# Routing points, banks, list table and load order changed in a linear attention kernel with two expert layers

## The edit

The points of a routing move: points 0 and 1 of routing n + 2 stand near the end of expert n, the others of routing n + 1 in expert n as before. The transposes write to `turned` (two hidden banks and one ring bank), so the output of the expert before is evicted while the next one has begun. The table of the list is made by 24 small operations on 16-bit numbers in place of one large one on 32-bit numbers. The products of the points have 128 columns of weights (zeros beside the eight experts). The first gather is waited for by tile, and products up by part. Five output rows stand ahead of the last logits. Part of routing 0 (constants, the best expert of the first 21 token columns) is done before the last logits. Loads of w_in, w_out and w_outT are split among the queues of SyncE and ScalarE and issued in another order.

```diff
-BESIDE = [0, KT * ST + 2] + [1, 4] * (ROUNDS - 2) + [1, 5] + [3, 3, 8]
+POINT_AT = (53, 54, 11, 12, 16, 17, 22, 23, 27, 28, 33, 37, 40, 47)
-ROWS_FIRST = 12
+ROWS_FIRST = (3, 2, 7)
...
 SCALAR_EARLY = order("""
-    log0 Xa0 Xb0 T0 log1 Xc0 Xa1 KV0 Xb1 log2 Xc1 Xa2 Y0 T1 KV1 Xb2 log3 Xc2 log4 T2 Xa3 Y1 KV2 Xb3 Xc3
+    log0 wi0 Xa0 Xb0 T0 log1 Xc0 Xa1 KV0 Xb1 log2 Xc1 woT0 Xa2 Y0 T1 KV1 Xb2 log3 Xc2 log4 wo0 T2 Xa3 Y1
...
+        turned = (h_ps[:, 0, :], h_ps[:, 1, :], ring[:, 0, :])
...
 # SyncE queue
-            load_wi(0)
             sp_.dma_start(wg[:, :, 0:E], ...)
-            sp_.dma_start(woT, ...)
+            load_v(3)
             load_kq(4)
-            load_v(3)
+            store_features(0)
             load_f(5)
-            load_wo(0)
+            load_kq(5)
+            store_features(1)
             load_v(4)
-            load_wi(1)
-            load_kq(5)
+            store_features(2)
+            load_v(5)
+            load_f(6)
+            load_kq(6)
+            store_features(3)
+            load_v(6)
+            load_f(7)
+            load_wi(nc.sync, 1)
+            load_wo(nc.sync, 1)
...
 # ScalarE, expert kn
                 for kk in range(KT):
-                    nc.scalar.activation(xgT[:, kk, :], x2_ps[:, kk, 0:CAP], ACT.Copy)
+                    nc.scalar.activation(xgT[:, kk, :], turned[kk][:, 0:CAP], ACT.Copy)
+                if kn:
+                    rows_of(kn - 1)            # the copy of the expert before, from x2_ps to ysb
                 for ft in range(FT2): ...
...
 # VectorE, one round of the search
-                        chain(V.scalar_tensor_tensor(out=cand, in0=rise, scalar=floor, in1=cuts[:, r, :], ...))
-                        note(V.tensor_scalar(new, rise, floor, None, ALU.add))
-                    ready(V.tensor_tensor(above, weff, cand, ALU.is_ge), 2 * r)
+                        chain(V.tensor_scalar(new, rise, floor, None, ALU.add))
+                        ready(V.scalar_tensor_tensor(out=above, in0=tried, scalar=new, in1=of_all,
+                                                     op0=ALU.add, op1=ALU.is_le), 2 * r)
...
 # VectorE, the table of the list
-                V.tensor_tensor(onelow, low (broadcast to [P, NC, P]), lowno (the same), ALU.is_equal)
+                for c in range(NC):
+                    last = V.tensor_scalar(onelow[:, c, :], lowno_b[:, :], low[:, c:c + 1], None, ALU.is_equal)
...
 # TensorE
-                            last = nc.tensor.matmul(ring[0:E, 0, 0:TMAX], best[:, c, :], above[:, c, 0:TMAX], ...)
+                            last = nc.tensor.matmul(ring[:, 0, 0:TMAX], best_wide[:, c * E:c * E + P], above[:, c, 0:TMAX], ...)
...
                 if kind == "T":
-                    if (a, n) == (0, 0):
-                        pe.wait_ge(s_xg[par], (half + 1) * 48)
-                        pe.wait_ge(s_y, kn + 1)
-                    last = nc.tensor.transpose(x2_ps[:, a, n * P:(n + 1) * P], ...)
+                    if kn == 0:
+                        if a == 0:
+                            pe.wait_ge(s_xg_first[n], 16)
+                    elif (a, n) == (0, 0):
+                        pe.wait_ge(s_xg[par], (half + par) * 48)
+                    last = nc.tensor.transpose(turned[a][:, n * P:(n + 1) * P], ...)
                 elif kind == "U":
-                        if a == 0:
-                            pe.wait_ge(s_xgT, (kn + 1) * KT)
+                    if a == 0:
+                        pe.wait_ge(s_xgT, kn * KT + n + 1)
                 else:                              # "D"
                         if a == 0:
+                            pe.wait_ge(s_y, kn + 1)
...
+                for m in range(len(UP_DOWN)):
+                    for j in range(POINTS):
+                        routed = kn + 1 if j >= 2 else kn + 2
+                        if POINT_AT[j] == m and routed < E:
+                            if j == 2:
+                                pe.wait_ge(s_xgT, (kn + 1) * KT)
+                            point(routed, j)
+                    product(kn, par, half, m)
```

More of the change, by code:

```diff
@@ L76 @@
     for n in range(KT if kind == "U" else ST)]
-BESIDE = [0, KT * ST + 2] + [1, 4] * (ROUNDS - 2) + [1, 5] + [3, 3, 8]
-BESIDE.append(len(UP_DOWN) - sum(BESIDE))
-UPS_BEFORE_LIST = sum(m == ("U", m[1], KT - 1) for m in UP_DOWN[:sum(BESIDE[:LIST])])
-ROWS_FIRST = 12
+POINT_AT = (53, 54, 11, 12, 16, 17, 22, 23, 27, 28, 33, 37, 40, 47)
+UPS_BEFORE_LIST = sum(m == ("U", m[1], KT - 1) for m in UP_DOWN[:POINT_AT[LIST]])
+ROWS_FIRST = (3, 2, 7)
 ROWS_BESIDE = [1, 4] * (ROUNDS - 1) + [1, 5, 3, 3]
-ROWS_BESIDE += [FT * TT - ROWS_FIRST - sum(ROWS_BESIDE), 0]
+ROWS_BESIDE += [FT * TT - sum(ROWS_FIRST) - sum(ROWS_BESIDE), 0]
 def early(u):
@@ L409, in build @@
         s_xg = [sem(f"s_xg{i}") for i in range(2)]
+        s_xg_first = [sem(f"s_xg_first{m}") for m in range(ST)]
         s_w1 = [sem(f"s_w1{i}") for i in range(2)]
@@ L435, in features_out, with load_wi, load_wo @@
                                  ).then_inc(s_x[t % 2][p], 16)
+        def load_wi(engine, h):
+            fs = slice(h * F1 // 2, (h + 1) * F1 // 2)
+            engine.dma_start(wi[:, :, fs], w_in.rearrange("(k p) f -> p k f", p=P)[:, :, fs]).then_inc(s_wi[h], 16)
+        def load_wo(engine, h):
+            ts = slice(h * FT // 2, (h + 1) * FT // 2)
+            engine.dma_start(wo[:, ts, 0:DM], w_out.rearrange("(t p) d -> p t d", p=P)[:, ts, :]).then_inc(s_wo[h], 16)
         block = ctx.enter_context(nc.Block())
@@ L507, in _ @@
             load_f(4)
[L508 to L517, removed]
-            load_wi(0)
             sp_.wait_ge(s_wgpad, 1)
             sp_.dma_start(wg[:, :, 0:E], w_gate.rearrange("(k p) e -> p k e", p=P)).then_inc(s_woT, 16)
-            sp_.dma_start(woT, w_outT.rearrange("(k p) f -> p k f", p=P)).then_inc(s_woT, 16)
+            load_v(3)
             load_kq(4)
-            load_v(3)
+            store_features(0)
             load_f(5)
-            load_wo(0)
+            load_kq(5)
+            store_features(1)
             load_v(4)
-            load_wi(1)
-            load_kq(5)
-            for u in range(UNITS):
-                store_features(u)
[L532 to L536, removed]
+            store_features(2)
[7 more added lines that the diff above has]
+            load_wo(nc.sync, 1)
+            sp_.dma_start(con[:, :], cst[:, ROUTE0:]).then_inc(s_con, 16)
+            load_kq(7)
+            load_v(7)
+            for u in range(PAIRS, UNITS):
+                store_features(u)
+                if u + 4 < UNITS:
                     load_f(u + 4)
@@ L748, in _ @@
             nc.gpsimd.memset(run[:, :], 0.0).then_inc(s_set, 1)
+            nc.gpsimd.memset(best_wide[:, NC * E:], 0.0).then_inc(s_set, 1)
+            nc.gpsimd.memset(flag[:, :], 0.0).then_inc(s_set, 1)
+            nc.gpsimd.memset(sums[:, :], 0.0).then_inc(s_set, 1)
             pool.sem_inc(s_stored, 1)
@@ L765, in rows_in @@
                         out=xg[:, par, m, :], out_offset=None, in_=x2_dram,
-                        in_offset=bass.IndirectOffsetOnAxis(ap=idx[:, par, m:m + 1], axis=0)).then_inc(s_xg[par], 16)
+                        in_offset=bass.IndirectOffsetOnAxis(ap=idx[:, par, m:m + 1], axis=0)
+                    ).then_inc(s_xg[par] if kn else s_xg_first[m], 16)
             def weights_in(kn, par, which):
@@ L869, in _ @@
                         features_out(act, u, 1)
+                elif name == "wi":
+                    load_wi(nc.scalar, 0)
+                elif name == "woT":
+                    act.dma_start(woT, w_outT.rearrange("(k p) f -> p k f", p=P)).then_inc(s_woT, 16)
+                elif name == "wo":
+                    load_wo(nc.scalar, 0)
                 elif name == "log":
@@ L899, in list_out, with rows_of @@
                 nc.scalar.activation(idx[:, slot, :], ring[:, 2, 288:288 + ST], ACT.Copy, bias=float(N // 2)).then_inc(s_list, 1)
[L901 to L917, removed]
+            def rows_of(kn):
                 act.wait_ge(s_my, kn + 1)
@@ L920, in expert @@
                 nc.scalar.activation(ysb, x2_ps[:, :, 0:DM], ACT.Copy).then_inc(s_y, 1)
-            list_out(0, 0)
[L923 to L927, removed]
+            def expert(kn):
+                for kk in range(KT):
+                    act.wait_ge(s_mT, kn * KT + kk + 1)
+                    nc.scalar.activation(xgT[:, kk, :], turned[kk][:, 0:CAP], ACT.Copy).then_inc(s_xgT, 1)
+                if kn:
+                    rows_of(kn - 1)
+                for ft in range(FT2):
+                    if kn < E - 1 and ft == UPS_BEFORE_LIST:
+                        list_out(kn + 1, (kn + 1) % 2)
+                    act.wait_ge(s_mh, kn * FT2 + ft + 1)
+                    nc.scalar.activation(hid[:, ft, :], h_ps[:, ft % 2, 0:CAP], ACT.Relu).then_inc(s_hr, 1)
+                if kn < E - 1 and UPS_BEFORE_LIST == FT2:
+                    list_out(kn + 1, (kn + 1) % 2)
+            list_out(0, 0)
+            for kn in range(E):
```

(145 more changed lines are left out.)

27 lines of the change are left out of this document (15 added, 12 removed).

## The computation

```python
# attention with a forget gate: B, H, S, D = 4, 8, 768, 48
state = f[:, :, t, :, None] * state + einsum('bhd,bhe->bhde', k[:, :, t], v[:, :, t]);  y[:, :, t] = einsum(q, state)
# first layer: 3072 tokens, 384 features, 2048 hidden
x = softplus(x @ w_in) @ w_out
# second layer: 8 experts with room for 384 tokens each, 1024 hidden
logits = x @ w_gate
order = np.argsort(-logits.flatten())
for idx in order:                       # greedy: the highest logit first
    tok, e = idx // E, idx % E
    if assigned[tok] >= 0 or counts[e] >= cap: continue
    assigned[tok] = e;  counts[e] += 1
for e in range(E):
    out[assigned == e] = relu(x[assigned == e] @ w1[e]) @ w2[e]
```

## The kernel as it stood

| | |
|---|---|
| median of 3 runs | 1062.89 us (1062.75 to 1063.04) |
| the profiled execution's own time | 1059.64 us |
| its span in the profile | 1057.5 us |
| TensorE (PE) busy | 999.0 us, 94% |
| VectorE (DVE) busy | 539.7 us, 51% |
| ScalarE (ACT) busy | 458.1 us, 43% |
| GpSimd (POOL) busy | 287.5 us, 27% |
| share of PE in the chain that ended last | 90% |

### Its profile

One profiled execution on the slowest core, in us unless ns is written; L12 is line 12 of the kernel. 1 busy time (PEld: TensorE's weight loads), 2 busy tenths in 40 slices (PEclk: granted clock), 3 DMA queues, 4 the chain that ended last, 5 costly groups with the idle time before them and its releaser, 6 DMA issues.

```text
span 1057.5 us, 23141 instructions
## 1 busy us (share of the span) xinstructions
PE 999.0 (94%) x9422; PEld 598.6 (57%) x9422; DVE 539.7 (51%) x1283; ACT 458.1 (43%) x1078; POOL 287.5 (27%) x279
## 2 busy tenths in 40 slices
PE   6579999999999999999999999878999999999996
PEld 5546655655656655655655654445555555555553
DVE  7465454544544554554554322474665665756600
ACT  6266466566666666656656546101111111111120
POOL 1065233433533433523433200010302112113021
PEclk9689999999999999999999999997999999999999
DMA  5931211111111111111111000022413304314220
GB/s 156 334 91 31 57 35 52 52 35 48 56 35 48 56 33 48 59 30 48 60 30 35 12 30 0 8 77 81 152 64 114 142 23 165 128 38 164 90 75 23
DMA packets 51306, 74.46 MB, mean 70 GB/s; under 512 B 27009, under 2 KB 45569, under 8 KB 48769
## 3 DMA queue, kind: packets, MB, share of 16 engines
q1 hardware_dynamic: 45344, 38.27, 12.4%
q0 software_dynamic: 5376, 34.61, 8.9%
q10 hardware_dynamic: 480, 0.11, 0.1%
HBM read 58.80 MB, written 9.44 MB: 65 GB/s over the span
## 4 chain that ended last, share of the span: by engine, by line
PE 90%; ACT 3%; DVE 2%; DMA 2%; issue 1%; SPq 1%; POOL 0%; ACTq 0%; POOLq 0%; DVEq 0%
PE banks L1402 24%; PE banks L1417 22%; PE banks L1538 13%; PE banks L1547 11%; PE banks L1449 3%; PE banks L1329 3%; PE banks L1501 3%; PE banks L1349 2%; PE banks L1324 2%; PE banks L1366 1%; PE banks L1559 1%; PE banks L1307 1%; DMA xT<-work 1%; ACT work L904 1%; PE banks L1294 1%
## 5 line engine op out<-in xcount | busy, mean ns | idle before, releaser
L1402 PE MATMUL banks<-xT,wi 128*128 128x384 f32 x768 | 274.1, 495 | 2.4 <-DVE g L1003 1.2
L1417 PE MATMUL banks<-wo,g 128*128 128x392 f32 x672 | 245.4, 501 | 0.0
L704 POOL TENSOR_TENSOR work<-work 128x384 f32<-128x384 f32 x112 | 131.4, 1193 | 250.1 <-ACT work L620 239.2
L1402 PEld LDWEIGHTS banks<-xT,wi 128*128 128x128 f32 x768 | 140.3, 190 | 96.2 <-DVE work L1003 5.9
L1417 PEld LDWEIGHTS banks<-wo,g 128*128 128x128 f32 x672 | 121.2, 190 | 74.0
L1538 PE MATMUL banks<-work 128*128 128x384 f32 x384 | 148.3, 513 | 5.4 <-ACT work L904 5.4
L813 ACT ACTIVATE sp<-banks 128x384 f32<-128x384 f32 x128 | 62.8, 491 | 201.5 <-PE banks L1402 201.5
L1003 DVE SCALAR_TENSOR_TENSOR g<-banks,sp 128x384 f32<-128x384 f32 x112 | 62.1, 554 | 145.0 <-ACT sp L817 145.0
L1547 PE MATMUL banks<-work 128*128 128x384 f32 x336 | 119.8, 492 | 0.0
L909 ACT ACTIVATE work<-banks 128x384 f32<-128x384 f32 x64 | 31.4, 491 | 201.9 <-PE banks L1538 201.9
L710 POOL TENSOR_TENSOR work<-work 128x384 f32<-128x384 f32 x84 | 84.7, 1022 | 125.7 <-ACT work L627 125.7
(11 more groups left out here) (164 smaller groups left out, 1023.6 us busy)
## 6 DMA issues: line engine op xcount, KB each, us to landing
work<-in_f SPq DMA_DIRECT2D x64, 72.0 KB, 2.1
work<-in_k SPq DMA_DIRECT2D x64, 72.0 KB, 2.0
work<-in_q SPq DMA_DIRECT2D x64, 72.0 KB, 2.0
work<-in_v SPq DMA_DIRECT2D x32, 144.0 KB, 2.1
x_rows<-x2s SPq DMA_DIRECT2D x7, 576.0 KB, 3.3
xT<-work SPq DMA_DIRECT2D x94, 36.0 KB, 1.9
wi<-in_w_in SPq DMA_DIRECT2D x2, 1536.0 KB, 10.7
work<-in_w_outT SPq DMA_DIRECT2D x1, 3072.0 KB, 16.3
```

Source lines behind the costliest of these rows:

```text
L704: ops.tensor_tensor(dst[rows, z, :], src[rows, s, :], expo[rows, (7 * u + e) % EXPO, :], ALU.mult).then_inc(done, 1)
L1402: last = nc.tensor.matmul(h_ps[:, n % 2, 0:TOK], wi[:, kk, ft * P:(ft + 1) * P], xT[:, t % 2, kk, :], start=(kk == 0), stop=(kk == KT - 1))
L1417: last = nc.tensor.matmul(x2_ps[:, m, 0:OW], g[:, n % 4, m * P:(m + 1) * P], wo[:, ft, :], start=(ft == 0), stop=(ft == FT - 1))
```

## On the chip

Faster: a run takes 2.8% less time than it did.

The kernel took 1032.93 us (median of 4 runs, 1031.92 to 1034.42) against 1062.82 us before on the same chip: a ratio of 0.9721, 95% interval 0.9704 to 0.9738, 29.9 us less. The forecast was 1042.5 us, with a range of 1034 to 1052.

The account below looks back on a forecast made before the run. TensorE was taken to set the time, busy for 999 of 1057.5 us, so gains were its idle time removed plus matmul time saved: 7 + 3 + 1.5 + 7 + 2 = 20.5 us, hence 1042.5 us, range 1034 to 1052.

Parts of the forecast that it names:

- Width of the points' weights: Experts' points: 24 products take 0.92 us with 8 columns, 0.76 at most with 128; 0.05 us in each of 40 points, 2 us.
- Nothing more comes, as the work between is gapless: Experts: beyond the 7 us at boundaries and 2 us from full-width weights, no further gain.
- The boundary: Seven expert boundaries: TensorE's waits of 0.37 us (output's eviction) and 0.69 us (turned rows) both vanish, 7 us.
- The list's table: Middle: table ends sooner, but first gather also waits for the rows' store; small operations about 0.11 us each.
- the slower end that the forecast named: Experts: small operations at 0.2 us, 128-column weights not hidden; 3 to 4 us waits per expert, about 1067 us; slower 0.04.
- Loads at the start: Start: ScalarE's 11.25 us wait behind feature stores; later weight halves put behind first stores give about 7 us back.
- Rows ahead and gather by tile: Middle: five output rows fill gaps around last logits, 3 us; gathering by tile saves 1.5 of 2.2 us transposes plus eviction.

## Afterwards

### Why the forecast was too careful

The forecast was 20.5 us less; measured were 29.9 us (27.1 us in the pair of profiled executions, of which the one before was itself 3 us under its median). The direction and several mechanisms were right, but two steps were not, and errors of both signs partly cancelled: the rounds of the search gave far more than forecast, the start gave less, and the list cost time. The main cause of the outcome is the sum of two things on TensorE. Its small matmuls among large ones now have the full shape, which shortens every round of the search: with the old width put back, the part of the kernel behind the first products of the first layer was 12.5 us longer. And it no longer waits at the boundary of two experts: with the old banks put back, the span was 9.8 us longer.

A point is a place where VectorE hands something to TensorE and waits for its answer; a round of the search has two, point 0 with 24 small products and point 1 with one, and products of the experts or the output rows between and behind them.

- **Width of the points' weights, forecast 2 us: this is the step that failed.** The forecast compared only the length of 24 products with 8 and with 128 weight columns, and gave 0.05 us to each of 40 points. With the old width put back in the changed kernel, the span was 11.3 us longer, and the ratio to before went from 0.9721 to 0.9866. With the wide weights alone in the kernel before, the time was 8.8 us shorter; by its rows 8.3 us of that are shorter rounds. The 24 products take the same 0.92 us in both forms. What goes is the change of shape at each edge: tiles of 128 by 8 and of 8 by 128 between float32 products of 128 by 128 cost about 0.1 us at every change, and a round has four changes. The Trainium skill ("TensorEngine Tiling (Array Packing)", Key Properties) has a rule that fits: a change of the tiling mode drains TensorE. The trace agrees as far as it goes: the weights of point 1 are loaded 0.20 us before its matmul when the shapes are alike, and together with it when they are not; that TensorE drains in between is not shown. Whether the 8 columns or the 8 partitions cost more was not tried alone.
- **"Nothing more comes, as the work between is gapless": this failed too.** The rows of PE show hardly any wait within an expert, but a round with four products behind point 1 was a loop through VectorE, whose comparison ended 0.15 us before each next point 0. With one small operation more in VectorE's chain such rounds took 4.54 us and not 4.41, and experts 40.1 us and not 39.8: the shorter chain was worth about 3 us that the forecast left out.
- **The boundary, forecast 7 us: right.** The waits of 0.37 and 0.69 us seen before are gone at all seven boundaries, as forecast, which is 7.4 us and more. With the transposes back in the output's banks, and points 0 and 1 still in front, TensorE waited 1.31 us at each boundary, and the span was 9.8 us longer. So the banks are needed; whether they would do without the moved points was not tried.
- **The list's table: the forecast had it faster, at about 0.11 us an operation, and it is slower.** The 24 operations take 3.98 us (0.17 us each), the one operation 3.35 us, and TensorE waits 0.62 us for them in each of seven experts. With the one operation back the changed kernel took 1029.8 us, 3.5 us less by the ratios. The wait stood at the list, not at the next point 0 where the forecast looked for it. It was the milder form of the slower end that the forecast named, which wanted 0.2 us an operation and weights of 128 columns that no longer hide; these did hide (24 products in 0.92 us with either width). The large operation spends 0.14 us on each 128 elements, less than the 0.17 us from one small operation to the next, so the shorter numbers did not make up for the count. The Trainium skill ("VectorE: DVE Perf Modes", The TRN2 errata) states a fixed cost for each instruction, measured at about 150 cycles, and by its 0.96 GHz that is an estimate of 0.16 us. The trace is in line with it: a small operation lasts 0.25 us from start to end, though the next one starts after 0.17 us.
- **Loads at the start, forecast 7 us: about 3.** The wait of 11.25 us on ScalarE went, but the first products started at 61.73 us against 64.65. TensorE had a new wait of 3.94 us, for a load of forget gates beside the load of w_in's first half. With the load of w_in issued later, that wait went, one of 4.51 us stood one unit later, and nothing was gained: a wait seen in one place was taken for time to be had. The start varied from 60.5 to 65.0 us among profiles with the same order of loads, so the 3 us are themselves uncertain, and what limits the start stays open.
- **Rows ahead and gather by tile, forecast 3 + 1.5 us: right in kind, measured 4.1 and 1.0 us, with a gain unforeseen.** These are read from the two profiles; neither was tried alone. TensorE stood still for less time before the output rows (0.35 us at the last logits in place of 2.28). The granted clock behind it was 1.00, where it had been 0.50 from 667 to 670 us, and a row (two products) took 0.66 us and not 0.80: 1.8 us of the 4.1. For the gather the forecast read 2.2 us as transposes plus eviction; the transposes alone took 2.18 us, and with the eviction it was 2.76 us to the first products up.
- **The end, not in the forecast: 2.4 us.** 0.7 us is the wait for the turned rows, which is gone. The other 1.7 us are clock: behind waits of 1.31 and 0.69 us it was 0.50 from 1015 to 1018 us before, and is 1.00 now. This can't be put down to the waits. With the wide weights alone in the kernel before, both waits were the same and the clock stayed at 1.00 all the same, 48 products taking 15.75 us and not 17.41. Why the clock fell in the one and not in the other stays open.

By parts, in the pair of profiles: 2.9 us at the start, 4.1 us from rows ahead with their clock less the later logits, 1.6 us from the first five rounds (width and chain), 1.0 us from the gather, 15.0 us in the experts (about 12 from rounds, 7 from boundaries, less 4.3 for the list), 2.4 us at the end.

### What to carry to other kernels

Between large matmuls, give a small one the full shape, with zeros around it, where the zeros cost no time of their own: what it saves is at its edges, so compare start to start over the neighbours, and look at when the weights are loaded, not at the length of the small products. A stretch with hardly any idle time in TensorE's rows can still be a loop through another engine: compare the end of that engine's last operation with the start of the matmul, and count products times their best pace. Before one large VectorE operation is split into many on shorter numbers, multiply the count by the spacing of such operations in the trace.

### What the runs showed of the hardware

- Matmuls of 128 by 8 and 8 by 128 among those of 128 by 128 lengthened a round by 0.21 us on the path from point 0 to point 1, and by 0.42 us where TensorE itself was the limit.
- The 24 weight loads of 128 columns took 0.82 us, those of 8 columns 0.81 us: the number of columns made hardly a difference here.
- Behind waits of 1.31 and 0.69 us at the last boundary the granted clock fell to 0.50 for about 3 us in one profile, which cost 1.7 us, and stayed at 1.00 in another with the same waits: from one profile such a loss is not to be put down to the wait before it.
- A load of forget gates took 5.66 us beside a load of 1.5 MB from another engine's queue, 2.1 us being the median of all 64 such loads. With the large load issued 9.8 us later, TensorE did not wait for this one: a queue of its own had not kept the large load from delaying the small one.
